# Attention and two MLPs on one core: the order of each attention period, and what runs at its two ends, is changed

### What does this kernel compute?

```
# q, k, v: (4, 8, 576, 64) fp32;  block-causal mask with blocks of 64
scores = q @ k^T / sqrt(64);  scores[block(row) < block(col)] = -1e9
attn   = exp(scores - max) / (sum + 1e-9);  o = attn @ v
x      = o.transpose(0, 2, 1, 3).reshape(2304, 512)
# first MLP, width 1536
g      = x @ w_gate;  y = (g * sigmoid(g) * (x @ w_val)) @ w_out
# second MLP, width 2048
h      = y @ w_in;  out = where(h > 0, h, exp(min(h, 0)) - 1) @ w_out2
```

### What was edited?

- Start: ScalarE's queue issues the load of the first Q, ahead of its table load; the sync queue begins with K. K and Q are transposed ahead of the tails. Warm-up is 12 transposes in place of 18, and 20 more follow the first tails' transposes. The scores wait for the tails only where they use them (the last group).
- Each period: scores go 0, 1, 2, 4, 3, 6, 5 in place of 2, 1, 0, 4, 3, 6, 5; V products, copies, maxima and exponentials are reordered to match, with the maxima of five blocks of the next pair taken at the end of a period; PSUM banks are reassigned. Gate weights are loaded and split one period earlier.
- Drain: the first gate product stands ahead of the transposes of group 6 and the V products, the second between the early and the late V products; four units of the next MLP weights are converted in three portions during pair 15 (three in one before), and two of their low parts are made there on GpSimd in place of one. Some waits ask for less.
- No arithmetic, size or amount of data is changed but for the 14 more dummy transposes.

```diff
     NRAW = 3
-    WARM_UP = 18
+    WARM_UP = 12
+    STAY_WARM = 20
     NG = 4
...
         kq_tail = sb("kq_tail", [P, 2, D], FP32, attn)
+        v_nat = sb("v_nat", [P, 2, QT, D], FP32, attn)
         k_hi, k_lo, q_hi, q_lo = [], [], [], []
...
             k_lo.append(sb(f"k_lo{c}", [P, S], FP32R, attn))
-        for c in range(2):
             q_hi.append(sb(f"q_hi{c}", [P, NB, P], FP32R, attn))
             q_lo.append(sb(f"q_lo{c}", [P, NB, P], FP32R, attn))
-        v_nat = sb("v_nat", [P, 2, QT, D], FP32, attn)
         probs = [sb(f"probs{b}", [P, (b // 2 + 1) * P], FP32, attn) for b in range(NB)]
...
+
+        ps_h = [ps_h[g] for g in (2, 1, 0, 3)]
         ps_y = ps("ps_y", 4 * BANK)
-        S_AT = (0 * BANK, 0 * BANK + SPLIT_Q, 1 * BANK, 1 * BANK + SPLIT_Q, 2 * BANK, 0 * BANK, 2 * BANK, 0 * BANK, 2 * BANK - S // 2)
+        S_AT = (1 * BANK, 1 * BANK + SPLIT_Q, 2 * BANK, 2 * BANK + SPLIT_Q, 0 * BANK, 0 * BANK, 1 * BANK, 0 * BANK, 2 * BANK - S // 2)
...
-        KQ_ORDER = (('q', 1), ('t', 1), ('k', 1))
-        S_ORDER = ((2, 0), (1, 0), (0, 0), (4, 0), (3, 0), (6, 0), (5, 0))
+        KQ_ORDER = (('q', 1), ('k', 1), ('t', 1))
+        S_ORDER = ((0, 0), (1, 0), (2, 0), (4, 0), (3, 0), (6, 0), (5, 0))
         PT_ORDER = ((3, -1), (4, -1), (2, -1), (6, -1), (5, -1), (1, 0), (0, 0))
-        PV_ORDER = (('Ae', -1), ('Be', -1), ('Bl', -1), ('Al', -1))
-        P_ORDER = ((1, 0), (0, 0), (3, 0), (6, 0), (5, 0), (8, 0), (7, 0), (4, 1), (2, 1))
-        KQ_HI_ORDER = (('q', 1), ('t', 1), ('k', 1))
-        PT_HI_ORDER = ((5, -1), (1, 0), (0, 0), (3, 0), (4, 0), (2, 0), (6, 0))
-        O_ORDER = (('B', -1), ('early', -1), ('A', -1))
-        MAX_ORDER = ((4, 0), (3, 0), (2, 0), (1, 0), (0, 0), (6, 0), (5, 0), (8, 0), (7, 0))
-        W_ORDER = ((3, -1), (4, -1), (2, -1), (6, -1), (5, -1), ('q', 1), (1, 0), ('t', 1), (0, 0), ('k', 1))
-        W_FILLED = ((3, -1, 2), (4, -1, 1), (2, -1, 0), (6, -1, 1), (5, -1, 0), ('q', 1, 1), ('t', 1, 2),
-                    (1, 0, 0), (0, 0, 1), ('k', 1, 0))
-        S_FILLED = ((2, 0, 2), (1, 0, 1), (0, 0, 0), (4, 0, 2), (3, 0, 0), (6, 0, 1), (5, 0, 0))
-        O_FILLED = (('early', -1, 0), ('B', -1, 1), ('A', -1, 1))
+        PV_ORDER = (('Be', -1), ('Ae', -1), ('Bl', -1), ('Al', -1))
+        P_ORDER = ((7, -1), (0, 0), (1, 0), (4, 0), (3, 0), (2, 0), (6, 0), (5, 0), (8, 0))
+        KQ_HI_ORDER = (('q', 1), ('k', 1), ('t', 1))
+        PT_HI_ORDER = ((2, -1), (6, -1), (5, -1), (1, 0), (0, 0), (3, 0), (4, 0))
+        O_ORDER = (('early', -1), ('B', -1), ('A', -1))
+        MAX_ORDER = ((6, 0), (5, 0), (8, 0), (7, 0), (1, 1), (0, 1), (3, 1), (4, 1), (2, 1))
+        W_ORDER = ((6, -1), (5, -1), ('q', 1), (1, 0), ('k', 1), ('t', 1), (0, 0), (3, 0), (4, 0), (2, 0))
+        W_FILLED = ((3, -1, 1), (4, -1, 2), (2, -1, 0), (6, -1, 1), (5, -1, 0), ('q', 1, 2), ('k', 1, 1),
+                    (1, 0, 0), ('t', 1, 2), (0, 0, 0))
+        S_FILLED = ((0, 0, 1), (1, 0, 2), (2, 0, 0), (4, 0, 1), (3, 0, 0), (6, 0, 1), (5, 0, 0))
+        O_FILLED = (('early', -1, 1), ('B', -1, 0), ('A', -1, 1))
         PERIODS = range(-6, PAIRS + 6)
         def counts(order):
...
-        O_EARLY, O_LATE = 0 * BANK, (1 * BANK, 1 * BANK)
+        O_EARLY, O_LATE = 1 * BANK, (1 * BANK, 0 * BANK)
         def in_units(w, slots, b):
...
         consts = sem("consts")
+        ones_set = sem("ones_set")
         pads_zeroed = sem("pads_zeroed")
...
+        def row(n):
+            return (n % B) * H + 2 * (n // B)
+
+        def full_tiles(rows, n):
+            return rows[row(n):row(n) + 2, 0:FULL, :].rearrange("h (t p) d -> p t h d", p=P)
+
...
         def _(sp):
...
-
-            def row(n):
-                return (n % B) * H + 2 * (n // B)
-
-            def full_tiles(rows, n):
-                return rows[row(n):row(n) + 2, 0:FULL, :].rearrange("h (t p) d -> p t h d", p=P)
             def tail(rows, n):
...
             def load_q(n):
-                if not here(n):
-                    return
-                if n > 0:
-                    at_least(sp, kq_done, kq_at["q", n - 1])
+
+                if not 0 < n < PAIRS:
+                    return
+                at_least(sp, kq_done, kq_at["q", n - 1])
                 for h in range(2):
...
             def period(n):
-                move(n - 2, 1)
+                load_k(n + 1)
+                if n + 1 < NU0 + NRAW:
+                    load_unit(n + 1)
                 move(n - 2, 0)
-                load_q(n + 2)
-                if n < NU0 + NRAW:
-                    load_unit(n)
+                load_tails(n + 1)
                 spread_rcp(n - 2)
                 load_v(n + 1)
-                load_tails(n + 2)
-                load_k(n + 2)
                 if n == PAIRS:
...
                 store_rcp(n - 1)
+                load_q(n + 2)
+                move(n - 1, 1)
...
-                    at_least(gp, s_done, NG_S * PAIRS)
+                    at_least(gp, s_done, NG_S * (PAIRS - 1))
+                    at_least(gp, kq_done, 3 * PAIRS)
                     split_lo(NU0)
+                    split_lo(NU0 + 1)
                 at_least(gp, p_done, max(p_at[b, n] for b in range(NB)))
...
             def period(n):
+                fold(n - 2, 0)
                 normalize(n - 2)
-                split_gate(n - 1)
+                split_gate(n)
                 split_v(n + 1)
                 denominators(n)
-                fold(n - 1, 0)
                 fold(n - 1, 1)
...
-            for u in range(NU0 + 1, len(gate_units + mlp1_units + mlp2_units)):
+            for u in range(NU0 + 2, len(gate_units + mlp1_units + mlp2_units)):
                 split_lo(u)
...
         def _(pe):
+            def stay_warm(count):
+                for _ in range(count):
+                    pe.transpose(ps_o[:, 0:P], ident[:, :], ident[:, :])
+
             def transpose_full(what, nat, n):
...
                     at_least(pe, gp_pads_zeroed, 1)
-                at_least(pe, w_out, max(w_at[what, n] for what in ("k", "t", "q")))
+
+                at_least(pe, w_out, max(w_at[what, n] for what in (("k", "t", "q") if i == NG_S - 1 else ("k", "q"))))
                 at_least(pe, p_done, s_before[i, n])
...
             def period(n):
...
                 transpose_probs(n - 1, 4)
-                outputs_early(n - 1, 0)
+                scores(n, 0)
                 transpose_probs(n - 1, 2)
-                scores(n, 2)
-                scores(n, 1)
-                transpose_probs(n - 1, 6)
-                scores(n, 0)
-                transpose_probs(n - 1, 5)
-                outputs_early(n - 1, 1)
                 if n == PAIRS:
...
                     at_least(pe, x_split, 1)
+                    at_least(pe, p_done, p_at[NB - 1, n - 1])
+                    gate(0, 0, 0)
+                scores(n, 1)
+                scores(n, 2)
+                transpose_probs(n - 1, 6)
+                outputs_early(n - 1, 1)
+                transpose_probs(n - 1, 5)
+                scores(n, 4)
+                outputs_early(n - 1, 0)
+                if n == PAIRS:
                     at_least(pe, p_done, NB * PAIRS)
-                    gate(0, 0, 0)
-                scores(n, 4)
+                    gate(0, 0, 1)
+                scores(n, 3)
                 transpose_q(n + 1)
-                scores(n, 3)
+                transpose_k(n + 1)
+                transpose_probs(n, 1)
+                scores(n, 6)
+                outputs_late(n - 1, 1)
+                scores(n, 5)
                 transpose_tails(n + 1)
-                transpose_probs(n, 1)
-                outputs_late(n - 1, 1)
-                scores(n, 6)
-                scores(n, 5)
+                if n == -1:
+                    stay_warm(STAY_WARM)
                 transpose_probs(n, 0)
-                transpose_k(n + 1)
                 outputs_late(n - 1, 0)
-                if n == PAIRS:
-                    gate(0, 0, 1)
             def hidden1(slots, dst, c, par, f):
...
                     if f == 0:
-                        pe.wait_ge(x_done, PAIRS)
+                        at_least(pe, o_out, 3 * PAIRS)
                 if f == 0:
...
             pe.wait_ge(consts, 2)
-            for _ in range(WARM_UP):
-                pe.transpose(ps_o[:, 0:P], ident[:, :], ident[:, :])
+            stay_warm(WARM_UP)
             for n in PERIODS:
...
             def period(n):
+                exps(n - 1, 7)
+                probs_to_hi(n - 1, 2)
+                exps(n, 0)
+                exps(n, 1)
+                probs_to_hi(n - 1, 6)
+                exps(n, 4)
                 probs_to_hi(n - 1, 5)
                 if n == PAIRS:
-                    hi_units(mlp1_units, NU0, NRAW, KD)
-                exps(n, 1)
-                exps(n, 0)
+                    hi_units(mlp1_units, NU0, 3, KD)
                 exps(n, 3)
+                exps(n, 2)
+                exps(n, 6)
                 q_to_hi(n + 1)
-                exps(n, 6)
```

(97 more changed lines are left out.)

### What does the profiler show before the change?

How to read it: one execution, slowest core, us unless ns; L and a number is a source line. 1 busy time by engine, 2 the same in 40 slices (tenths; PEclk the granted TensorE clock), 3 DMA queues, 4 the chain that set the end, 5 groups by cost and what they waited for, 6 DMA issues and landing times.

```text
span 1076.4 us, 15842 instructions
## 1 busy us (share of the span) xinstructions
PE 1057.8 (98%) x6098; PEld 1006.2 (93%) x6098; DVE 463.3 (43%) x924; ACT 409.4 (38%) x969; POOL 213.9 (20%) x219
## 2 busy tenths in 40 slices
PE   7999999899999999999999999999999999999998
PEld 7999999899999999999999999798999999899997
DVE  6888988542232232232322322633334333333332
ACT  5999999743121221221211224523222222222221
POOL 3476777854000000000000023620000000000000
PEclk8999999999999999999999999999999999999999
DMA  4566556244000000000000022400000000000000
GB/s 98 127 151 148 140 143 158 60 132 115 1 1 1 1 1 1 2 1 1 1 1 1 1 60 59 137 30 30 1 1 30 1 29 0 0 29 0 30 1 30
DMA packets 76163, 47.15 MB, mean 44 GB/s; under 512 B 60992, under 2 KB 60992, under 8 KB 76096
## 3 DMA queue, kind: packets, MB, share of 16 engines
q1 hardware_dynamic: 76096, 46.23, 16.3%
HBM read 36.70 MB, written 4.79 MB: 39 GB/s over the span
## 4 chain that ended last, share of the span: by engine, by line
PE 92%; POOL 2%; ACT 2%; DVE 1%; DMA 1%; issue 1%; SPq 1%; ACTq 0%; POOLq 0%; DVEq 0%
PE ps_h L710 28%; PE ps_y L786 18%; PE ps_h L802 18%; PE ps_y L733 14%; PE ps_o L652 5%; PE ps_w L641 3%; PE ps_s L628 2%; PE ps_s L630 2%; PE ps_s L629 2%; PE ps_w L587 1%; DMA rcp_cols<-rcp_rows 1%; POOL o_sum L545 1%; POOL Wv L503 0%; PE ps_o L740 0%; POOL v_both L521 0%
## 5 line engine op out<-in xcount | busy, mean ns | idle before, releaser
L786 PE MATMUL ps_y<-Wo,Wg 128*128 128x512 f32 x648 | 161.6, 394 | 2.4 <-DVE Wg L1163 2.4
L1146 DVE TENSOR_TENSOR act_t<-ps_h,act_t 128x384 f32<-128x384 f32 x72 | 40.1, 557 | 261.9 <-ACT act_t L952 261.9
L997 ACT ACTIVATE act_t<-ps_h 128x384 f32<-128x384 f32 x96 | 47.2, 492 | 274.9 <-PE ps_h L802 272.3
L710 PE MATMUL ps_h<-x_hi,Wg 128*128 128x384 f32 x576 | 147.3, 336 | 1.8 <-issue 1.0
L802 PE MATMUL ps_h<-x_hi,Wv 128*128 128x384 f32 x576 | 147.3, 336 | 0.0
L733 PE MATMUL ps_y<-u_hi,Wo 128*128 128x384 f32 x576 | 146.2, 334 | 0.7 <-issue 0.7
L710 PE MATMUL ps_h<-x_hi,Wv 128*128 128x384 f32 x576 | 146.1, 334 | 0.0
L786 PEld LDWEIGHTS ps_y<-Wo,Wg 128*128 128x128 f32 x648 | 120.3, 188 | 25.6 <-DVE Wg L1163 3.7
L1178 DVE TENSOR_SCALAR act_t<-act_t 128x384 f32<-128x384 f32 x96 | 37.4, 390 | 243.4 <-ACT act_t L997 243.4
L952 ACT ACTIVATE act_t<-ps_h 128x384 f32<-128x384 f32 x72 | 35.4, 492 | 249.1 <-PE ps_h L710 249.1
L802 PEld LDWEIGHTS ps_h<-x_hi,Wv 128*128 128x128 f32 x576 | 105.8, 188 | 6.1
(11 more groups left out here) (94 smaller groups left out, 1831.6 us busy)
## 6 DMA issues: line engine op xcount, KB each, us to landing
raw<-in_moe_w_out SPq DMA_DIRECT2D x28, 256.0 KB, 2.7
o_sum<-o_both SPq DMA_DIRECT2D x32, 144.0 KB, 2.3
rcp_cols<-rcp_rows SPq DMA_DIRECT2D x32, 144.0 KB, 3.3
q_nat<-in_q SPq DMA_DIRECT2D x32, 128.0 KB, 2.4
k_nat<-in_k SPq DMA_DIRECT2D x32, 128.0 KB, 2.4
v_nat<-in_v SPq DMA_DIRECT2D x32, 128.0 KB, 3.2
raw<-in_moe_w_in SPq DMA_DIRECT2D x16, 256.0 KB, 3.1
out<-y_sb SPq DMA_DIRECT2D x5, 768.0 KB, 3.6
```

What stands on the lines that cost most here:

```text
L710: last = pe.matmul(dst[:, 0:CH], in_cols(slots, part, kt, f), x, start=(kt == 0 and i == 0), stop=(kt == KD - 1 and i == 2))
L786: last = pe.matmul(ps_y[:, t * BANK:(t + 1) * BANK], g[f % NG][:, toks], w[part], start=(f == 0 and i == 0), stop=(f == NF2 - 1 and i == 2))
L997: act.activation(act_t[f % 2][:, :], ps_h[f % NG][:, 0:CH], ACT.Exp).then_inc(e_done, 1)
L1146: dve.tensor_tensor(a, g[:, 0:CH], a, ALU.mult).then_inc(gs_done, 1)
```

### How fast was the old version?

| what | before |
|---|---|
| time, median of 3 | 1076.62 us |
| profiled execution, its own time | 1078.22 us |
| its span | 1076.4 us |
| TensorE busy | 1057.8 us (98%) |
| VectorE / ScalarE / GpSimd busy | 463.3 / 409.4 / 213.9 us |
| warm-up transposes start | 1.54 us |
| first Q transposes start | 5.43 us |
| tail subtractions on VectorE ahead of the first k_lo | 0.23 + 0.45 us |
| first k_lo written | 9.88 us, takes 0.69 us |
| first scores start | 10.72 us |
| mean granted TensorE clock | 0.995 |

### What was predicted before the run?

TensorE, busy 98% of the span, was taken as the bound. From 1076.6 us, 1.7 at the start and 5.3 in the drain came off, the middle counted nothing, and 1.0 was added back: 1070.6 us, range 1063.5 to 1077.

### What happened to the run time?

New time over old: 0.998, so close to no change.

The changed kernel takes 1075.13 us (median of 13 runs, 1073.53 to 1076.53); the kernel before took 1077.27 us in the same comparison (13 runs, 1075.96 to 1078.45). The ratio is 0.998, interval 0.9973 to 0.9988: 2.1 us or 0.2% faster.

What follows compares the result with a forecast made beforehand.

Steps and rivals of the forecast that it cites:

- k_lo 0.7 us earlier: Start: with K ahead of the tails, VectorE skips the tail subtractions (0.68 us) before k_lo; 0.7 us gained.
- twenty extra transposes fill the hole and keep the clock up: Start, 7 to 15 us: dummy transposes should keep up the granted clock, 0.69 before; only about 1 us counted.
- a gain of 1.7 us: Start: sum of 0.7 us for earlier k_lo and about 1 us for the clock.
- no difference here: Middle: TensorE and ScalarE nearly full, no work removed, every order between them changed; no gain or loss taken.
- The tenth of a microsecond per period: Middle: allowance for reordering, worth 1.6 us over 16 pairs, said to make most of the range.
- 2.2 for the hole: Drain: the first gate fills the last pair's probability transposes' wait for pt_lo, saving 2.2 us.
- 1.1 for the gate at full clock: Drain: the first gate took 3.16 us at the lower clock against 2.08 us for the second; 1.1 us gained.
- about 2 for slow work and smaller waits: Drain: about 1 us for other slow work, perhaps 1 us for the earlier weight unit split and smaller waits.
- the weight unit: Drain: a weight unit split earlier, which with the smaller waits behind gives perhaps 1 us.
- The rival: Each period: new order frees a PSUM bank late, 0.7 us on each of 15 periods, about 1081 us; slower: 0.07.

### Why was the prediction wrong?

I forecast 6 us less, 1070.6 us; it was 2.1 us less by the medians (1075.13 against 1077.27), and 3.0 us between the two profiled executions: 1.75 us from the steady periods, 1.64 us from the drain, and at the start nothing (0.39 us lost, within the spread of single executions). The direction was right, the size was not, and the parts came from other places than I had said.

**The main cause of the outcome.** The change removed both long waits of TensorE, 3.4 us ahead of the first scores and 2.2 us in the drain, but little of that reached the end. At the start 4.1 us of dummy transposes stand where the first wait was, and the first scores begin 3.8 us after their operands are ready (13.27 against 9.48 us). In the drain a chain of 6.5 us from the last V product to the first MLP's third gate product is as long as before, and 2.1 us of it now show as a wait. Removing both obstacles shows it: without the dummy transposes, and with VectorE's fold of the last pair moved behind the first two multiplications of the MLP, the changed kernel takes 0.9944 (0.993 to 0.9958) of the time before, 6.0 us less, against 0.998 (0.9973 to 0.9988).

**The start.** I said that loading and transposing K ahead of the tails brings k_lo 0.7 us earlier. That held: it is written by 9.48 us, against 10.57 us before. Of these 1.09 us, 0.6 belong to the order. The other 0.5 is the clock in that one execution: the first four Q transposes took 0.86 us there (5.43 to 6.29 us) and 0.43 us (5.38 to 5.81) in the kernel before with only a later DMA moved, where k_lo starts at 9.37 us against 8.79 in the changed kernel. What the issue of Q and K by two engines brings was not separated. The Trainium skill, page DMA: Bandwidth & Descriptors, section Rules for kernel authors, says that spreading DMAs over engines only saves sequencer issue time. The traces agree: the first K load is issued at 0.83 us in place of 3.29, beside Q's at 0.75, but from issue to landing the K loads take 3.7 us in place of 2.6 and the Q loads 3.3 in place of 2.5, with a weight load and a V load now issued within the same 4 us.

The step that failed is that twenty extra transposes fill the hole and keep the clock up, worth another 1 us. I took the clock's benefit and never priced the transposes, though the 18 warm-up ones before took 3.89 us from start to start (1.54 to 5.43 us), 0.22 us each. The tails' transposes, put in front of them, first wait 2.0 us until VectorE has written q_lo out of their PSUM bank; then the 20 take 4.12 us at the lower clock, to 13.27 us. The hole they were to fill would have ended at about 9.5 us. The scores did run faster, but pair 0 reached its last score group at 18.82 us against 18.43 before, where I had a gain of 1.7 us; other executions have 17.92 and 19.02 us with this start, and 17.81 us with the old one. With the 20 transposes left out, it reached it at 16.27 and 16.21 us in two kernels, and in the one that leaves out nothing else the ratio went from 0.998 to 0.9964.

The Trainium skill, page TensorE: Matmul & The Clock Gate, section What's actually happening, says that the clock has two levels, 1.2 and 2.4 GHz, and that the moment of the change differs from run to run. The traces agree: the same 20 transposes took 4.12 us in the changed kernel and 3.38 us (8.98 to 12.36 us) in the changed kernel with only the second gate put back behind the late V products, which is the same program up to there.

**The middle.** I took no difference here and left it to the range. It gained 1.75 us over 15 periods, a little more than the drain (1.64). (The tenth of a microsecond per period that I allowed for it, 1.6 us, is the right size for this; it is not most of a range that goes 7 us below and 6 us above the forecast, as I had written.) In the kernel before ScalarE waited in six periods, up to 1.0 us each and 3.7 us in all, for GpSimd's fold, which stood behind a normalization that waited for the reciprocals' DMA. I had read only averages (TensorE 49.89 of 50 us busy), in which six stalls hardly show. The kernel before with only that DMA issued earlier in each period lost these waits, took 1.21 us less in the middle and 1.5 us less as a whole by the ratio (0.9986). The other 0.5 us of the middle was not traced to one part of the new order.

**The drain.** I summed 5.3 us: 2.2 for the hole, 1.1 for the gate at full clock, and about 2 for slow work and smaller waits. The first two came as said: the hole is gone and the first gate takes 2.18 us in place of 3.16. The step that failed is adding them up as time off the end. The chain of the last pair (copy out, DMA, two folds, wait for the reciprocals, normalization, first multiplication) starts at the last V product, and nothing in the change shortens it: 6.45 us before and 6.47 us after until the third gate. The drain could gain only what the last V product came earlier: measured from the first matmul of pair 15's last score group in either kernel, 212.97 - 198.39 = 14.58 us against 215.75 - 199.75 = 16.00, so 1.4 us. The second gate, which had covered 2.08 us of that chain, was moved ahead of the product; that is where 2.1 us went. Together they are the 3.5 us that TensorE's own work and waits ahead of the last V product became shorter. So the 2.2 and the 1.0 us are in it, and of my about 2 us for other slow work, the weight unit and smaller waits only some 0.3 us came there and 0.2 us behind the third gate: that term was mis-sized too. Putting the second gate back behind the late V products changed nothing either (ratio 0.9979): the late V products then wait 0.9 us for the low part of their probabilities and 0.7 us for a copy out of PSUM. Only moving VectorE's fold and normalization of the last pair behind the MLP's first two multiplications paid, by the traces: alone it made the drain 1.08 us shorter (873.93 against 875.01 us), while the whole time (ratio 0.9976) does not show it clear of noise; where the dummy transposes were left out as well, it was 2.21 us (873.56 against 875.77 us). The rest of the wait came back at the first output product, whose weights were not split yet.

**The rival.** A PSUM bank that comes free late in each period, 1081 us, did not come, and the periods after are alike: the last score group of pairs 2 to 5 starts at 42.46, 54.48, 66.50 and 78.51 us, 12.0 us apart.

### What carries over to other kernels?

Dummy work that keeps TensorE's clock up is on the critical path as soon as it is longer than the wait it fills, and it should be priced at the lower clock, at which it may well run (0.206 us a transpose here, against 0.11). When work is moved to fill a wait, ask what it covered where it stood, and follow the fixed chain (DMA, in-order queue) that starts behind it: the end moves only by as much as that chain starts earlier or gets out of the queue of the next work. A bound engine that is 99% busy on average can still hide single stalls of 0.5 to 1 us; compare the lengths of the periods before taking the middle as unchanged.

### What was not expected of the hardware?

- The granted clock of a window cannot be trusted in the first microseconds: it reads 1.00 from 9.00 to 12.30 us in the changed kernel, while the transposes there take 0.206 us each, about twice the 0.11 us of the later ones. The time from one instruction to the next shows the level.
- The clock also falls in some executions and not in others behind the same short waits. With 18 warm-up transposes it was at 0.50 from 22.5 to 25.8 us and from 220.5 to 223.8 us, behind waits of TensorE of 0.82 and 2.06 us; the changed kernel has waits of 0.82 and 2.10 us at the same places and reads 1.00 behind both. The first fall made a period of 13.10 us out of one of 11.62.
- Executions of one kernel differ with it: the two of the changed kernel with a mean granted clock of 0.995 took 1075.68 and 1076.53 us, the eleven with 0.997 or more 1073.53 to 1075.43 us.
